# First sort of a two-layer expert kernel: work moved from GpSimd to VectorE and to the start, TensorE's counts and one gate step reordered

**Profile.** How to read it: one execution, slowest core, us unless ns; L and a number is a source line. 1 busy time by engine, 2 the same in 40 slices (tenths; PEclk the granted TensorE clock), 3 DMA queues, 4 the chain that set the end, 5 groups by cost and what they waited for, 6 DMA issues and landing times.

```text
span 1218.4 us, 27873 instructions
## 1 busy us (share of the span) xinstructions
PE 1183.6 (97%) x9799; PEld 1145.0 (94%) x9799; DVE 965.1 (79%) x1568; ACT 815.9 (67%) x1476; POOL 417.3 (34%) x421
## 2 busy tenths in 40 slices
PE   6998989999999999999999999999999999999997
PEld 6984579999999999999999999999999999999996
DVE  5997768888777777789877789987777777788885
ACT  5994567878666666666666656566666666677874
POOL 5554123223211212122312153443435444345431
PEclk9999999999999999999999999999999999999999
DMA  8999968888767676779777676556666666678780
GB/s 299 364 331 374 128 205 269 269 272 281 232 216 237 209 241 220 225 177 255 208 230 227 209 204 231 194 196 217 217 217 220 225 228 217 211 248 290 256 271 17
DMA packets 194898, 284.35 MB, mean 233 GB/s; under 512 B 39478, under 2 KB 155026, under 8 KB 194802
## 3 DMA queue, kind: packets, MB, share of 16 engines
q1 hardware_dynamic: 182418, 250.00, 65.3%
q0 software_dynamic: 12384, 33.10, 7.8%
HBM read 250.48 MB, written 33.49 MB: 233 GB/s over the span
## 4 chain that ended last, share of the span: by engine, by line
PE 86%; DVE 8%; issue 3%; ACT 2%; DMA 1%; POOL 0%; SPq 0%; DVEq 0%; ACTq 0%; POOLq 0%
PE back L1783 38%; PE bank L1762 33%; PE bank L1754 3%; PE bank L1731 3%; PE back L1598 2%; PE bank L1574 2%; PE bank L1756 1%; DVE w2l L511 1%; DVE w1l L503 1%; PE bank L1642 1%; DVE hl L920 1%; DVE gx L527 1%; ACT w1h L1342 1%; PE back L1666 1%; PE bank L1666 0%
## 5 line engine op out<-in xcount | busy, mean ns | idle before, releaser
L1762 PE MATMUL bank<-xs,w1h 128*128 128x256 f32 x2496 | 463.1, 284 | 2.4 <-DVE h_sum L913 1.6
L1783 PE MATMUL back<-w2h,hh 128*128 128x264 f32 (+1 forms) x1376 | 392.8, 285 | 0.4 <-DVE hl L920 0.4
L1783 PE MATMUL back<-w2l,hh 128*128 128x264 f32 (+1 forms) x1376 | 389.8, 283 | 0.0
L1783 PE MATMUL back<-w2h,hl 128*128 128x264 f32 (+1 forms) x1376 | 388.6, 282 | 0.0
L1762 PEld LDWEIGHTS bank<-xs,w1h 128*128 128x128 f32 x2496 | 381.8, 188 | 5.3 <-issue 1.5
L1495 ACT ACTIVATE hh<-bank 128x512 fp32r<-128x512 f32 x312 | 186.5, 598 | 277.1 <-PE bank L1762 275.1
L1762 PE MATMUL bank<-xs,w1l 128*128 128x256 f32 x1248 | 348.9, 280 | 0.0
L920 DVE SCALAR_TENSOR_TENSOR hl<-bank,hh 128x512 fp32r<-128x512 f32 x312 | 215.3, 690 | 113.8 <-ACT hh L1495 111.4
L503 DVE TENSOR_TENSOR w1l<-w1raw,w1h 128x1024 fp32r<-128x1024 f32 x188 | 230.3, 1225 | 46.0 <-ACT w1h L1342 45.1
L1783 PEld LDWEIGHTS back<-w2h,hh 128*128 128x128 f32 x1376 | 259.5, 189 | 0.6 <-DVE hl L920 0.6
L1783 PEld LDWEIGHTS back<-w2l,hh 128*128 128x128 f32 x1376 | 259.8, 189 | 0.0
(11 more groups left out here) (221 smaller groups left out, 1177.9 us busy)
## 6 DMA issues: line engine op xcount, KB each, us to landing
w1raw<-in_moe_w SPq DMA_DIRECT2D x94, 1024.0 KB
w2raw<-in_moe_w SPq DMA_DIRECT2D x94, 1024.0 KB, 5.6
rows_b<-yb SPq DMA_DIRECT2D x86, 128.0 KB, 2.5
xin<-in_x SPq DMA_DIRECT2D x19, 512.0 KB, 5.5
fin<-in_f_logit SPq DMA_DIRECT2D x19, 512.0 KB, 6.8
rows_a<-h_rows SPq DMA_DIRECT2D x12, 516.0 KB, 4.5
w_stage<-in_moe_w SPq DMA_DIRECT2D x12, 512.0 KB, 7.6
rows_a<-held SPq DMA_DIRECT2D x7, 516.0 KB, 6.7
```

What stands on the lines that cost most here:

```text
L1762: ins = mm(bank[j % UB][:, f * GW:(f + 1) * GW], w[p][:, o:o + P], xs[:, p, a, c * GW:(c + 1) * GW], start=k == 0, stop=k == 3 * DC - 1)
L1783: ins = mm(bank[Y_BANK + rows_slot(i, t)][:, 0:n], a[:, j, o:o + P], w[p][:, 2 * j + f, 0:n], start=(j, f, k) == (0, 0, 0), stop=(j, f, k) ...
```

**Timings so far.**

| what | us |
|---|---|
| median of 3 runs | 1220.01 |
| the profiled execution's own time | 1220.1 |
| its span | 1218.4 |
| TensorE busy in the span (97%) | 1183.6 |
| VectorE busy (79%) | 965.1 |
| ScalarE busy (67%) | 815.9 |
| GpSimd busy (34%) | 417.3 |
| first operation of the sort on VectorE (L557) starts | 93.58 |
| VectorE's first slot one-hots (L736) start | 123.51 |
| one gate step between table groups, from 139.84 to the next group at 142.66 | 2.82 |
| VectorE reads the finished table (L620) from | 143.49 |
| first product of the first expert tile (L1754) starts | 154.36 |

**Reference program.**

```python
# scan: h = f*h + (1-f)*x, f = lb + (1-lb)*sigmoid(f_logit), 10112 tokens
xn = x / (norm(x) + 1e-6); en = expert_emb / (norm(expert_emb) + 1e-6)
logits = xn @ en.T / tau            # second layer: logits = x @ w_gate
idx = argmax(logits, axis=1)
probs = exp(logits - logits.max(-1)); probs /= probs.sum(-1) + 1e-9
for e in range(8):                  # each layer, F = 1024
    m = idx == e
    out[m] = probs[m, e] * (relu(x[m] @ w1[e]) @ w2[e])
```

**Patch.** The two number tables (`lane_rep`, `tile_rep0`) get memory of their own and are made by GpSimd ahead of the scan. The fill of `where` and the two operations on the shifted logits go from GpSimd to VectorE. TensorE makes the sums before the cumulative counts, each with a semaphore. The eight slot operations become two over all experts. The gate step between groups 8 and 9 (`q == 8`) goes behind the table.

```diff
--- before.py
+++ after.py
@@ -173,6 +173,8 @@
         empty = sb("empty", [P, ST], fp32)
         expert = sb("expert", [P, ST], i32)
         meta = sb("meta", [P, 2 * ST], fp32)
+        lane_rep = sb("lane_rep", [P, P, 2], bf16)
+        tile_rep0 = sb("tile_rep0", [P, WA, 2], bf16)
 
         xb = sb("xb", [P, 2 * G, D + 2], fp32)
         xs = sb("xs", [P, 2, 2, DC * GW], f32r)
@@ -212,9 +214,7 @@
         ex = sb("ex", [P, ST, E], fp32, sr)
         shifted = sb("shifted", [P, ST, E], fp32, sr)
         norm_e = sb("norm_e", [P, TT], fp32, sr)
-        lane_rep = sb("lane_rep", [P, P, 2], bf16, sr)
         tile_rep = sb("tile_rep", [P, ST, 2], bf16, sr)
-        tile_rep0 = sb("tile_rep0", [P, WA, 2], bf16, sr)
         upto_e = sb("upto_e", [P, 3, E + 1], fp32, sr)
         unit_s = sb("unit_s", [P, 8, NP], fp32, sr)
         h_sum = sb("h_sum", [P, UB, 2 * P], fp32, sr)
@@ -267,6 +267,7 @@
         valp_ok = sem("valp_ok")
         valt_ok = sem("valt_ok")
         tab_ok = sem("tab_ok")
+        cum_ok = sem("cum_ok")
         pair_out = sem("pair_out")
         w1_in = [sem(f"w1_in{n}") for n in range(2)]
         w2_in = [sem(f"w2_in{n}") for n in range(2)]
@@ -563,6 +564,8 @@
                 link(v.tensor_tensor(oh[:, 0:T, :], key[:, 0:T, :],
                                      over_e(row(FIRST_R)), ALU.is_equal))
                 mark["oh"] = count[0]
+                link(v.memset(where[:, :, T:T + 1], -1.0))
+                link(v.tensor_tensor(shifted[:, 0:T, :], logit[:, 0:T, :], over_e(row(MAX_R)), ALU.subtract))
 
                 dve.wait_ge(pe_s, 2)
                 for b in range(2):
@@ -581,7 +584,8 @@
                 dve.wait_ge(pool_s, 2)
                 link(v.tensor_scalar(row(NORM_R), norm[:, :], 1e-6, None, ALU.add))
                 link(v.reciprocal(norm_e[:, :], row(NORM_R)))
-                mark["norm"] = count[0]
+                v.tensor_tensor(shifted[:, 0:T, :], shifted[:, 0:T, :], over_e(norm_e[:, :]),
+                                ALU.mult).then_inc(shift_ok, 2)
                 for _ in unit_list(PM):
                     pass
                 dve.wait_ge(act_s, 2)
@@ -594,22 +598,19 @@
                 link(v.tensor_copy(pair[:, 0:T, 1], tok_a[:, :]))
                 mark["pair"] = count[0]
 
+                dve.wait_ge(cum_ok, 1)
                 for b in range(2):
                     link(v.tensor_tensor(run_ap(before2, b, T), run_ap(before, b, T),
                                          bank[b][:, 0:EH * T], ALU.add))
-                for e in range(E):
-
-                    v.scalar_tensor_tensor(bv[:, e, :], b2[:, e, :], e8[:, 6, e:e + 1], oh[:, 0:T, e],
-                                           ALU.add, ALU.mult).then_inc(dve_c, 1)
-                count[0] += E
-                dve.wait_ge(dve_c, count[0])
+                link(v.tensor_tensor(b2, b2, e8[:, 6, :].unsqueeze(2).to_broadcast([P, E, T]), ALU.add))
+                link(v.tensor_tensor(bv, b2, oh[:, 0:T, :].rearrange("p t e -> p e t"), ALU.mult))
                 link(v.tensor_reduce(row(SLOT_R), bv.rearrange("p e t -> p t e"), AX.X, ALU.add))
                 link(v.tensor_copy(ints[:, 0, 0:T], row(SLOT_R)))
                 link(v.tensor_scalar(ints[:, 1, 0:T], ints[:, 0, 0:T], 7, None, ALU.arith_shift_right))
                 link(v.tensor_scalar(ints[:, 2, 0:T], ints[:, 0, 0:T], P - 1, None, ALU.bitwise_and))
                 link(v.tensor_copy(where[:, :, 0:T], ints[:, 1:3, 0:T]))
 
-                dve.wait_ge(rep_ok, 3)
+                dve.wait_ge(rep_ok, 2)
                 for q, t0 in enumerate(range(0, T, RC)):
                     one_hots(q, t0, min(RC, T - t0), ST, tile_rep)
 
@@ -1187,6 +1188,10 @@
 
             pool.wait_ge(dve_c, mark["f"])
 
+            for table, count_t in ((lane_rep, P), (tile_rep0, WA)):
+                pool.iota(table[:, :, :], pattern=[[1, count_t], [0, 2]], base=0, channel_multiplier=0,
+                          allow_small_or_imprecise_dtypes=True).then_inc(rep_ok, 1)
+
             def a_half(k, c, nt):
                 w = nt * P
                 wait(pool, tanh_ok, k.value(2, c + 1))
@@ -1207,27 +1212,6 @@
 
             run_steps(pool, 0, NCH, a_step, LOOP_K, 2)
 
-            def number_tables():
-                for table, count_t in ((lane_rep, P), (tile_rep0, WA)):
-                    pool.iota(table[:, :, :], pattern=[[1, count_t], [0, 2]], base=0,
-                              channel_multiplier=0,
-                              allow_small_or_imprecise_dtypes=True).then_inc(rep_ok, 1)
-
-                pool.memset(where[:, :, TT:TT + 1], -1.0).then_inc(rep_ok, 1)
-
-            def shift_logits():
-
-                pool.wait_ge(dve_c, mark["max"])
-                largest = small[:, MAX_R, 0:TT].unsqueeze(2).to_broadcast([P, TT, E])
-                pool.tensor_tensor(shifted[:, 0:TT, :], logit[:, 0:TT, :], largest,
-                                   ALU.subtract).then_inc(shift_ok, 1)
-
-                pool.wait_ge(dve_c, mark["norm"])
-                pool.wait_ge(shift_ok, 1)
-                pool.tensor_tensor(shifted[:, 0:TT, :], shifted[:, 0:TT, :],
-                                   norm_e[:, :].unsqueeze(2).to_broadcast([P, TT, E]),
-                                   ALU.mult).then_inc(shift_ok, 1)
-
             def resort(r):
 
                 lo, hi = part_of(r)[0:2]
@@ -1240,10 +1224,6 @@
 
             norms(0, NCH - 2)
             norms(NCH - 2, NCH).then_inc(pool_s, 1)
-            pool.wait_ge(h_ok, 2 * NCH)
-            pool.wait_ge(back_ok, 2 * NCH)
-            number_tables()
-            shift_logits()
             for s in range(2):
                 pool.wait_ge(h_out[s], H_STORES)
             pool.wait_ge(held_out, HELD_STORES)
@@ -1443,7 +1423,7 @@
                 u = EARLY + SPREAD
                 for q, t0 in enumerate(range(0, TT, RC)):
                     scaled(q, min(RC, TT - t0), ST)
-                    if q % 3 == 2:
+                    if q in (2, 5):
                         keep_turned(u)
                         u += 1
                 keep_sums(0)
@@ -1674,19 +1654,20 @@
                     gate_step(u)
                 pe.wait_ge(dve_c, mark["oh"])
                 for b in range(2):
-
-                    mm(bank[b][:, 0:EH * T], upto[:, :], oh[:, 0:T, b * EH:(b + 1) * EH].rearrange("p t e -> p e t"),
-                       start=True, stop=True)
-                for b in range(2):
                     ins = mm(bank[2 + b][:, 0:EH * T], ones_b[:, :], oh[:, 0:T, b * EH:(b + 1) * EH].rearrange("p t e -> p e t"),
                              start=True, stop=True)
                 ins.then_inc(pe_s, 1)
+                for b in range(2):
+
+                    ins = mm(bank[b][:, 0:EH * T], upto[:, :], oh[:, 0:T, b * EH:(b + 1) * EH].rearrange("p t e -> p e t"),
+                             start=True, stop=True)
+                ins.then_inc(cum_ok, 1)
                 for u in range(EARLY, EARLY + SPREAD):
                     gate_step(u)
                 u = EARLY + SPREAD
                 for q, t0 in enumerate(range(0, T, RC)):
                     chunk(q, min(RC, T - t0), ST, bank[TAB_BANK][:, 0:2 * ST], q == 0, t0 + RC >= T)
-                    if q % 3 == 2:
+                    if q in (2, 5):
                         gate_step(u)
                         u += 1
                 for u in range(u, WUNITS + 1):
```

**Predicted.** The prediction took TensorE, fed by ScalarE and one load, to bound the sort. A saved wait and a start delay, -0.6 + 0.5, gave about 1219.9 us; it predicted 1219.8 us, between 1217.4 and 1221.7.

**After the run.** The edit hardly moved the run time (+0.33%).

The changed kernel is slower: 1224.24 us (median of 15 runs, 1221.78 to 1227.30) against 1219.80 us for the kernel before in 15 runs beside it, a ratio of 1.0033 with a 95% interval of 1.0026 to 1.0039. It lies above the 1221.7 us that the prediction gave as the most. The profiled execution took 1224.24 us, with a span of 1222.5 us; before it was 1220.1 and 1218.4.

The account below looks back on a forecast made before the run.

Parts of the forecast that it names:

- the 1221.7 us that the prediction gave as the most: Whole kernel: top of the predicted range 1217.4 to 1221.7 us; slower by over 0.2% got a chance of 0.07.
- VectorE's chain gets about 3.5 us shorter: In the sort: shorter copies, earlier sums and fewer slot operations let the one-hots start some 3.5 us earlier.
- the three small operations: VectorE in the sort: three places like the 1.19 us copy beside GpSimd's table, together returning about 3 us.
- The slot operations: VectorE in the sort: two slot operations in place of eight, saving about 0.5 us.
- That is off the path: Before the first table group: the shorter chain mostly gains nothing; ScalarE's factor, delayed by a load landing at 118.34, sets 128.16.
- Taking the gate step out of the groups: TensorE in the sort: the 2.8 us step moves behind the table, its work stays, and only 0.56 us is saved.
- The tables at the start delay VectorE beside them: Kernel start: GpSimd's 2 us of tables delay the scan up to 1.3 us; half counted, 0.4 to 0.7.
- the two terms: Saved wait for gathered rows, -0.6 us, against the delay from the number tables at the start, +0.5 us.
- The sum, "-0.6 + 0.5, about 1219.9 us": Whole kernel: saved wait plus start delay give about 1219.9 us; within 0.2% got a chance of 0.79.
- The strongest way to the other side: Start and sort: the whole start delay stays and nothing is saved before turn_x, 1221.3 us; no chance of its own given.

**Why the prediction failed.**

The main cause of the measured outcome is the place of one tile that the change doesn't name. The change gives the two number tables 640 bytes of memory ahead of `xs`, and each of the 3,744 full-size products that read `xs`, the operand that TensorE streams against the first weight, then takes 121.2 ns instead of 119.9 from its start to the start of the next one: 5.1 us together, of which the other products give 0.7 back. That is 1187.7 us of TensorE work instead of 1183.6, on the engine that is busy 97% of the span. Moving the tables' memory alone, with every instruction as before, took 1226.14 us against 1221.25; the whole change with `xs` back at its old address took 1220.82; a gap of 640 bytes ahead of `xs` alone took 1226.53, and the same gap behind `xs` 1221.53.

Point by point:

- *VectorE's chain gets about 3.5 us shorter.* It did: the slot one-hots began at 120.67 instead of 123.51, 2.8 us earlier, though the sort itself began 0.6 us later (its one-hot rows at 97.57, before 96.98), so the chain is 3.4 us shorter. The chain was as much shorter in the changed kernel with `xs` back at its address (26.5 us from the sort's first operation to the slot one-hots in both, and 29.9 to 30.6 in the six traces with the old instructions: the kernel before, the move of the tables' memory, and the four gaps). The parts: the three small operations that had stood beside GpSimd fell from 1.19, 1.16 and 1.17 to 0.17 us each, and VectorE waited 1.1 us less for the counts. The slot operations, for which I gave 0.5 us of saving, saved 0.2: eight took 2.29 us, the two take 0.82 and 1.29.
- *That is off the path, because the first table group waits for a load through ScalarE.* Right: the load landed at 118.38 (118.34 before) and the first group started at 128.21 (128.16). (The row of before names VectorE's `lane_oh` as what this group waited for, but the first of these was done at 124.63; ScalarE's factor, begun at 127.20, came later.) With `xs` back at its address the load landed at 120.55 and the first group started at 130.38, again 9.8 us behind the load, though the slot one-hots began at 121.89.
- *Taking the gate step out of the groups moves it and saves only TensorE's wait of 0.56 us for the rows.* Right: the finished table was read at 140.81 instead of 143.49 and the gather was issued at 142.47 instead of 145.15, but TensorE reached the turned rows at 149.34 instead of 149.57, since it now had three gate steps to do in between, not two. The size of the term is less sure than it looked: in the six traces with the old instructions this wait was 0.56 to 2.13 us, and 0.56 is the least of them; in the two with the new ones it was 0 and 0.24.
- *The tables at the start delay VectorE beside them, up to 1.3 us, and half of it may stay.* The mechanism held: the scaling of the expert vectors took 1.17 us instead of 0.40. The constants landed at 6.67 us in this execution, 0.45 earlier than before and earliest of all eight traces (these six and the two with the new instructions; 6.67 to 8.34), which is no effect of the change and hides most of the delay: TensorE's first transposes came only 0.33 us later. Counted from that landing they came 4.09 us behind it with the new instructions (4.08 with `xs` back at its address) and 3.31 in all traces with the old ones, so the delay is 0.78 us, somewhat more than the 0.4 to 0.7 counted. It wasn't taken up on the way to the sort, which started 83.2 to 83.5 us behind the first transposes in all eight.
- *Over the sort the two terms nearly cancel, -0.1 us in sum.* Not shown either way. The changed kernel was 0.2 us ahead at the first expert tile, but by the luck of its early constants: from their landing to that tile it took 147.5 us, and 148.6 with `xs` back at its address, against 147.1 to 148.1 in the six traces with the old instructions. The time of the whole change with `xs` back, 0.9992 of the kernel before (0.9982 to 1.0001), fits a small gain and none.
- *The sum, "-0.6 + 0.5, about 1219.9 us", with 1221.7 as the upper bound.* (The forecast itself said 1219.8, and neither of its bounds, 1217.4 and 1221.7, was worked out from a row.) This is the step that failed. It lists the instructions that the diff moves, takes the other 1,060 us as fixed, and puts the tables' new memory at nothing without giving a reason. The missing term, the effect of the tables' memory on where `xs` lies, is +4.4 us: from the first expert tile to the end the changed kernel took 1068.4 us instead of 1064.0. The strongest way to the other side that was named, 1221.3 us by a delay at the start, was the wrong one. That two lines of the diff turn overlaid tiles into tiles of their own, ahead of TensorE's operands, could be read from the diff; that it costs time could not be read from any row of before.

The Trainium skill, "SBUF — State Buffer", in "Who interferes with whom", says that a VectorE instruction in a mode that uses two ports, which a copy or an operation of a tensor and a scalar can enter, contends with GpSimd for a shared pair of ports: whoever issues first holds the pair for its whole instruction, and the other is blocked. The trace agrees where GpSimd made its tables and shifts: the copy of 8 elements took 1.19 us and ended with the table that GpSimd had begun before it, and 0.17 us when no table or shift ran. It doesn't agree for GpSimd's square roots: the same copy took 0.17 us while the last of them was running. The same section says that TensorE never waits on another engine; in these runs the cost of TensorE's products depends on where its operand lies, 119.9 or 121.2 ns each, and no run here shows whether another engine or a transfer has a part in that.

What stays open is why. A move of `xs` by 128 or 640 bytes costs time and one of 1,024 bytes doesn't, which fits a rule by which the place within a block of 256, 512 or 1,024 bytes decides; with three distances that is a guess, and the length of the block wasn't tried. The tiles behind `xs` moved with it each time; that they don't matter is shown for a move of 640 bytes alone. Nor was it tried whether the old place is a good one or only better than these, or whether the transfers and splits that run beside the products matter.

**What to carry to other kernels.**

When TensorE is busy for nearly all of the span, look at every line of a diff that adds, drops or resizes a tile, and ask which of TensorE's operands lies behind it: here 128 bytes in front of one tile cost 0.45%. Put new small tiles behind the hot ones (640 bytes there cost nothing), or pad them so that the hot tiles stay where they are, before judging what else the change does. And when busy time grows in instructions that the change didn't touch, with their count and their waits equal, test the addresses first: one kernel with the memory moved and nothing else settles it. Two more habits: where products overlap, read their cost from start to start and not from their durations; and before a start time in one trace is called 0.2 us early, look how much it varies among executions of the same instructions, here 1.5 us.

**What the runs showed of the hardware.**

- The cost of a TensorE product of 128x256 fp32 depends on the address of its streamed operand: with `xs` moved by 0 or 1,024 bytes a product took 119.8 to 120.0 ns from its start to the next start, and with `xs` moved by 128 or 640 bytes 120.9 to 121.2 (median durations 280 and 281 ns), at a mean granted clock of 0.995 to 0.997 in all eight traces. From the first expert tile to the end this makes 2.7 to 4.4 us.
- A VectorE copy of 8 elements took 1.19 us beside GpSimd's number table, but 0.17 us at 101.62 beside GpSimd's square roots: not every GpSimd instruction holds VectorE up. The square roots in the changed kernel, two instructions that end at 102.43 (the profiler's times on GpSimd are rough):

```profile
88.39 14.04 POOL L1207 TENSOR_TENSOR norm<-sumsq,half_c 128x72 f32<-128x72 f32 x2 [0.17 <-ACT xb L1385]
```
